# Attention kernel: preparation of the next head one tile earlier, new orders inside the tiles, and a shorter VectorE program

### What does this kernel compute?

```python
q_bits = (np.einsum('bhsd,dk->bhsk', q, proj) > 0)
k_bits = (np.einsum('bhsd,dk->bhsk', k, proj) > 0)
# q_bucket, k_bucket: the six bits as a number
mask = q_bucket[:, :, :, None] == k_bucket[:, :, None, :]
scores = scale * np.matmul(q, k.transpose(0, 1, 3, 2))
scores = np.where(mask, scores, -1000000000.0)
scores = scores - np.max(scores, axis=-1, keepdims=True)
attn = np.exp(scores)
attn = attn / (np.sum(attn, axis=-1, keepdims=True) + 1e-09)
out = np.matmul(attn, v)
```

### What does the change do?

1. TensorE's four transposes of the first group for head h + 2 are in tile 5 of head h, behind the closing; the second and third groups of head h + 1 are in tiles 0 and 1 of head h, the two projections in tiles 2 and 3 (before: transposes in tiles 0, 1, 2, projections in tiles 3 and 4). Head 1 has its first group in tile 0 of head 0. ScalarE's copies and VectorE's bits move with them.
2. TensorE's values come first in tile 0 and before the turn in tile 4; in tile 3 the values come last. ScalarE's group copy in tile 4 comes before the high parts, and its copy of q and k in tile 0 comes behind the exponential.
3. VectorE makes shift and scale of a tile by one instruction with two columns in place of two instructions, and the reciprocals of a head by one pair in tile 2 in place of a pair in each of tiles 2 and 5.

```diff
-        nmx = AR[:, (o := take(12)):o + 12]
-        scl = AR[:, (o := take(12)):o + 12]
-        nbs = AR[:, (o := take(12)):o + 12]
+        NM, SB = (carve(AR, take(24), [12, 2]) for _ in range(2))
...
                 def next_qk():
 
-                    if within(h + 1, 0, NH):
-                        copy_qk(h + 1, 1 - u, t)
+                    if t == NQ - 1 and within(h + 2, 0, NH):
+                        copy_qk(h + 2, u, 0)
+                    if t < 2 and within(h + 1, 0, NH):
+                        copy_qk(h + 1, 1 - u, t + 1)
 
                 if t == 0:
+                    if isinstance(h, int) and h == 0:
+                        copy_qk(1, 1, 0)
+                    exponential()
                     next_qk()
-                    exponential()
                     high_parts()
                 if t == 1:
                     exponential()
                     group_copy()
                     high_parts()
                     next_qk()
-                if t == 2:
-                    exponential()
-                    high_parts()
-                    next_qk()
-                if t in (3, 5):
+                if t in (2, 3):
                     exponential()
                     high_parts()
                 if t == 4:
                     exponential()
+                    group_copy()
                     high_parts()
-                    group_copy()
+                if t == 5:
+                    exponential()
+                    next_qk()
+                    high_parts()
...
+            dve.memset(NM.rearrange("p t c -> p (t c)"), 1.0).then_inc(spare_zero, 1)
...
                         dve.wait_ge(maxed, tau)
-                        dve.tensor_scalar(scl[:, c:c + 1], nmx[:, c:c + 1], MISS / 2, None, ALU.is_lt)
-                        dve.tensor_scalar(nbs[:, c:c + 1], nmx[:, c:c + 1], MISS / 2, nmx[:, c:c + 1], ALU.is_lt, ALU.mult).then_inc(shifts, 1)
+                        dve.scalar_tensor_tensor(out=SB[:, c, :], in0=NM[:, c, 1:2].to_broadcast([P, 2]), scalar=MISS / 2, in1=NM[:, c, :],
+                                                 op0=ALU.is_lt, op1=ALU.mult).then_inc(shifts, 1)
...
-                    c = (1 - u) * NQ + g * GT
-                    dve.tensor_scalar(rden[:, g * GT:(g + 1) * GT], rsum[:, c:c + GT], 1e-9, None, ALU.add).then_inc(recs, 1)
-                    dve.wait_ge(recs, 2 * n + 1)
-                    dve.reciprocal(rrec[:, g * GT:(g + 1) * GT], rden[:, g * GT:(g + 1) * GT]).then_inc(recs, 1)
+                    c = (1 - u) * NQ
+                    dve.wait_ge(probs, NQ * h)
+                    dve.tensor_scalar(rden, rsum[:, c:c + NQ], 1e-9, None, ALU.add).then_inc(recs, 1)
+                    dve.wait_ge(recs, 2 * h - 1)
+                    dve.reciprocal(rrec, rden).then_inc(recs, 1)
...
                 def next_bits():
 
                     if within(h + 1, 0, NH):
-                        bits_of(h + 1, 1 - u, t - 3)
+                        bits_of(h + 1, 1 - u, t - 2)
...
                     scaled_group()
                     maximum()
+                    next_bits()
                 if t == 3:
...
                 if t == 4:
                     shift()
                     low_parts()
-                    next_bits()
                     maximum()
                 if t == 5:
                     shift()
                     low_parts()
-                    reciprocals()
                     scaled_group()
                     maximum()
...
                 def next_head():
 
-                    if within(h + 1, 0, NH):
-                        if t < 3:
-                            transpose_qk(h + 1, 1 - u, t)
+                    if t == NQ - 1 and within(h + 2, 0, NH):
+                        transpose_qk(h + 2, u, 0)
+                    if t < NQ - 1 and within(h + 1, 0, NH):
+                        if t < 2:
+                            transpose_qk(h + 1, 1 - u, t + 1)
                         else:
-                            project(h + 1, 1 - u, t - 3)
+                            project(h + 1, 1 - u, t - 2)
...
                 if t == 0:
+                    values()
+                    if isinstance(h, int) and h == 0:
+                        score()
+                        transpose_qk(1, 1, 0)
+                        next_head()
+                    else:
+                        next_head()
+                        score()
+                    turn()
+                if t == 1:
                     next_head()
-                    score()
-                    turn()
-                    values()
-                if t == 1:
                     score()
                     values()
                     turn()
-                    next_head()
                 if t == 2:
                     score()
                     closing()
...
                 if t == 3:
                     score()
-                    values()
                     next_head()
                     turn()
+                    values()
                 if t == 4:
-                    next_head()
                     score()
+                    values()
                     turn()
-                    values()
                 if t == 5:
                     score()
                     closing()
+                    next_head()
                     turn()
                     values()
```

More of the change, by code:

```diff
@@ L669, in exponential @@
                         need(act, probs_t, 2 * tau - 4)
-                        act.activation(PR[te % 2].rearrange("p (b k) -> p b k", b=2), SP[te % 2][:, :, 0:HALF], ACT.Exp, bias=nbs[:, c:c + 1],
-                                       scale=scl[:, c:c + 1], accum_out=rsum[:, c:c + 1]).then_inc(probs, 1)
+                        act.activation(PR[te % 2].rearrange("p (b k) -> p b k", b=2), SP[te % 2][:, :, 0:HALF], ACT.Exp, bias=SB[:, c, 1:2],
+                                       scale=SB[:, c, 0:1], accum_out=rsum[:, c:c + 1]).then_inc(probs, 1)
                 def high_parts():
@@ L733, in _ @@
                 c = (tile // NQ % 2) * NQ + tile % NQ
-                act.activation(PR[tile % 2].rearrange("p (b k) -> p b k", b=2), SP[tile % 2][:, :, 0:HALF], ACT.Exp, bias=nbs[:, c:c + 1],
-                               scale=scl[:, c:c + 1], accum_out=rsum[:, c:c + 1]).then_inc(probs, 1)
+                act.activation(PR[tile % 2].rearrange("p (b k) -> p b k", b=2), SP[tile % 2][:, :, 0:HALF], ACT.Exp, bias=SB[:, c, 1:2],
+                               scale=SB[:, c, 0:1], accum_out=rsum[:, c:c + 1]).then_inc(probs, 1)
             for n in range(2):
@@ L1010, in scaled_group @@
                         return
-                    dve.wait_ge(recs, 2 * n + 2)
+                    dve.wait_ge(recs, 2 * h)
                     dve.wait_ge(fin, n + 1)
@@ L1024, in maximum @@
                         dve.wait_ge(scores, tau + 1)
-                        dve.tensor_reduce(out=nmx[:, c:c + 1], in_=SP[t % 2][:, :, 0:HALF], axis=AX.XY, op=ALU.max, negate=True).then_inc(maxed, 1)
+                        dve.tensor_reduce(out=NM[:, c, 1:2], in_=SP[t % 2][:, :, 0:HALF], axis=AX.XY, op=ALU.max, negate=True).then_inc(maxed, 1)
                 def next_bits():
                     if within(h + 1, 0, NH):
-                        bits_of(h + 1, 1 - u, t - 3)
+                        bits_of(h + 1, 1 - u, t - 2)
                 if isinstance(h, int) and h == NH - 1:
@@ L1056, in step @@
                     low_parts()
-                    reciprocals()
                     scaled_group()
                     maximum()
+            dve.wait_ge(spare_zero, 2)
             dve.wait_ge(bit_rows, 11)
@@ L1092, in _ @@
                                       PTH[1][:, 3 * b:3 * b + 3, cols].bitcast(f32), ALU.subtract).then_inc(end_lo, 1)
-            n = 4 * (NH - 1)
+            n = 2 * (NH - 1)
             dve.wait_ge(probs, TAU_END)
```

### Where does the old version spend its time?

How to read it: one execution, slowest core, us unless ns; L and a number is a source line. 1 busy time by engine, 2 the same in 40 slices (tenths; PEclk the granted TensorE clock), 3 DMA queues, 4 the chain that set the end, 5 groups by cost and what they waited for, 6 DMA issues and landing times.

```text
span 778.1 us, 13696 instructions
## 1 busy us (share of the span) xinstructions
PE 749.8 (96%) x4312; PEld 670.6 (86%) x4312; DVE 530.9 (68%) x1091; ACT 443.0 (57%) x884; POOL 170.3 (22%) x223
## 2 busy tenths in 40 slices
PE   7999999999999898999999998999999999999995
PEld 5899999999999887899999996888888888888884
DVE  6999989999999887888888885433454334643322
ACT  4787888778788664677777774324343233432310
POOL 8384434544546316100000000000010000010001
PEclk9999999999999996999999999999999999999999
DMA  4252222323221405756666664322333323342001
GB/s 127 73 187 80 70 74 76 81 68 88 71 76 43 137 11 167 249 193 210 215 206 210 213 209 146 97 96 82 115 115 125 106 82 106 115 132 81 1 1 54
DMA packets 66198, 89.27 MB, mean 115 GB/s; under 512 B 6816, under 2 KB 48736, under 8 KB 66144
## 3 DMA queue, kind: packets, MB, share of 16 engines
q1 hardware_dynamic: 62688, 79.15, 33.4%
q0 software_dynamic: 3456, 9.44, 3.6%
HBM read 74.52 MB, written 6.29 MB: 104 GB/s over the span
## 4 chain that ended last, share of the span: by engine, by line
PE 90%; DVE 6%; issue 1%; DMA 1%; ACT 1%; POOL 0%; POOLq 0%; ACTq 0%; DVEq 0%
PE PTP L1561 25%; PE SP L1561 12%; PE OT L1416 8%; PE SP L1384 8%; PE PTP L1573 7%; PE SP L1580 7%; PE PTP L1435 6%; PE PTP L1574 3%; PE SP L1581 3%; PE PRB L1338 3%; PE OT L1401 3%; PE PRB L1313 2%; DVE FR L919 2%; DVE AR L1025 1%; DVE FR L992 1%
## 5 line engine op out<-in xcount | busy, mean ns | idle before, releaser
L932 DVE TENSOR_TENSOR FR<-AR,FR 128x1024 fp32r<-128x1024 f32 (+3 forms) x191 | 180.9, 959 | 154.3 <-ACT FR L753 124.2
L1561 PE MATMUL PTP<-FR 128*128 128x512 f32 x864 | 203.1, 391 | 3.0 <-DVE FR L932 3.0
L1561 PEld LDWEIGHTS PTP<-FR 128*128 128x128 f32 x864 | 163.2, 189 | 37.3 <-issue 3.3
L753 ACT ACTIVATE FR<-AR 128x1024 fp32r<-128x1024 f32 x114 | 118.4, 1053 | 0.2 <-DMA AR<-in_moe_w_a_dram 0.2
L648 POOL DMA_INDIRECT out_dram<-AR x12 | 11.7, 975 | 447.0 <-DVE AR L1280 445.2
L1561 PE MATMUL SP<-FR 128*128 128x512 f32 x432 | 103.6, 389 | 0.0
L684 ACT ACTIVATE FR<-PTP 128x384 fp32r<-128x384 f32 x188 | 82.7, 496 | 31.7 <-PE PTP L1435 31.4
L670 ACT ACTIVATE AR<-SP,AR 128x768 f32<-128x768 f32 x95 | 95.0, 1000 | 7.2 <-DVE AR L982 5.4
L992 DVE TENSOR_TENSOR FR<-PTP,FR 128x384 fp32r<-128x384 f32 x186 | 94.6, 550 | 2.9 <-ACT FR L684 2.3
L1561 PEld LDWEIGHTS SP<-FR 128*128 128x128 f32 x432 | 81.1, 188 | 16.8
L1025 DVE TENSOR_REDUCE AR<-SP 128x1 f32<-128x768 f32 x96 | 91.3, 951 | 5.5 <-PE SP L1384 3.9
(11 more groups left out here) (150 smaller groups left out, 951.2 us busy)
## 6 DMA issues: line engine op xcount, KB each, us to landing
AR<-in_moe_w_dram SPq DMA_DIRECT2D x64, 512.0 KB, 4.3
AR<-in_moe_w_a_dram SPq DMA_DIRECT2D x18, 512.0 KB, 3.4
AR<-in_moe_w_b_dram SPq DMA_DIRECT2D x18, 512.0 KB, 3.4
AR<-in_moe_w_out_dram SPq DMA_DIRECT2D x18, 512.0 KB, 4.3
FR<-FR SPq DMA_DIRECT2D x32, 192.0 KB, 2.7
AR<-in_q_dram SPq DMA_DIRECT2D x16, 192.0 KB, 2.5
AR<-in_k_dram SPq DMA_DIRECT2D x16, 192.0 KB, 2.4
AR<-in_v_dram SPq DMA_DIRECT2D x16, 192.0 KB, 2.4
```

The source lines that it names most:

```text
L753: act.activation(ring(c)[0], RAW[c % NRAW], ACT.Copy).then_inc(chunk_hi, 1)
L932: return dve.tensor_tensor(out, a, b, op)
L1561: ins = pe.matmul(ps, l, r, start=first and m == 0, stop=last and m == 2)
```

### How long did it take before?

| | before |
|---|---|
| median of three runs | 780.58 us |
| the profiled execution: its time | 779.76 us |
| its span | 778.1 us |
| TensorE matmuls busy | 749.8 us (96%) |
| VectorE busy | 530.9 us (68%) |
| ScalarE busy | 443.0 us (57%) |
| GpSimd busy | 170.3 us (22%) |
| the chain that ended last: TensorE, VectorE | 90%, 6% |
| one turn (six transposes of probabilities) in that chain | 0.65 us |
| one score (four products) in that chain | 0.70 us |
| last score of the attention starts | 277.96 us |

### What did the forecast say?

The prediction took TensorE to bound the attention: of about 0.77 us lost per head, 0.5 would be gained after new waits, 7 us over 14 to 15 heads. It forecast 773.5 us, between 769.5 and 778.5.

### Faster or slower?

Change in run time: +1.2%.

The changed kernel takes 790.89 us (median of four runs, 790.05 to 791.1) against 780.85 us of the kernel before, run beside it: a ratio of 1.0125, 95% interval 1.011 to 1.014. It is 10 us slower, where 7 us less were forecast.

The account below looks back on a forecast made before the run.

Parts of the forecast that it names:

- The failed step: VectorE in the attention: loses six small shift and scale instructions and two for reciprocals, an estimated 0.6 to 0.7 us per head.
- TensorE bounds the attention: Attention: TensorE is busy for 100.02 of 101.00 us, and the chain of waits stays on it but for one step per head.
- three places: TensorE inside a head: loses 0.37 us at the second projection, 0.15 at the closing, 0.25 at the values of tile 5.
- 0.5 was forecast: Attention: gain per head left after some new waits of about 0.1 us each; over 14 to 15 heads 7 us.
- What removes the wait at the values of tile 5: Tile 5: one set of reciprocals replaces two, and four transposes (about 0.3 us) come before the turn and values.
- The strongest way to the other side: TensorE waits about 1.0 us per head for ScalarE's copy behind an exponential; loss exceeds gain by 0.25 us, time 784 us.
- the chance of 0.09: Whole kernel: the chance given to the change making it slower; faster by over 0.2% had 0.82, within 0.2% had 0.09.

### Why was the prediction wrong?

Forecast were 773.5 us, 7 less than before; measured were 790.9, 10 more.

**The main cause.** The change replaced two small VectorE instructions per tile, which read one tensor each, by one that reads two tensors from SBUF. While GpSimd executes its splits of q, k, v and of the early weight chunks, this instruction does not finish before GpSimd's operation does: it took 1.13 to 1.20 us instead of 0.16 once in each of twelve heads, and 1.60 to 2.26 us beside four halves of early chunk splits. With the two instructions put back alone, everything else of the change kept, the kernel took 775.3 us instead of 790.9; the kernel before with the one instruction alone took 790.2 us against 781.3; with GpSimd's splits of q and k shortened to a sixth, the held instruction took 0.16 us in the same place. The Trainium skill, "SBUF — State Buffer", section "Who interferes with whom", says that a VectorE instruction with two SBUF inputs contends with a GpSimd instruction that reads SBUF, since its second input comes through the read interface that both share. The traces agree: in each of five pairs read (1.20, 1.60, 2.18, 0.40 and 0.74 us) the ends lie within 0.02 us of each other.

**How it reached the end.** In the changed kernel the hold falls behind VectorE's bits for the first projection, where VectorE had no room. ScalarE idles 2.02 us before its exponential there, against 1.10 us with the two instructions; the low parts come behind the shift in VectorE's order, and TensorE's turn waits 0.71 us for them. A head went from 16.40 us (with the two instructions) to 17.31 us. Over twelve heads that is 12 x 0.91 = 10.9 us of the 16.2 us by which the last score starts later (289.0 against 272.8); the other 5 us fall on the heads at both ends, where the long holds beside the chunk splits are.

**The failed step** is the one that booked the shift as a saving: "VectorE loses six small instructions for shift and scale", put at 0.6 to 0.7 us less VectorE work per head together with the reciprocals. It gave the new form a cost with no row for it, and did not ask what GpSimd does meanwhile. In its place the runs show a loss: the one instruction made the kernel 15.6 us slower in the new orders and 8.9 us slower in the old ones. GpSimd's splits stood in the trace of before, one of them beside a shift:

```profile
205.43 0.82 POOL L534 TENSOR_TENSOR FR<-AR 128x384 fp32r<-128x384 f32 x1
...
205.52 0.15 DVE L981 TENSOR_SCALAR AR<-AR 128x1 f32<-128x1 f32 x1
```

That shift took its usual 0.15 and 0.20 us there, because it was of the other form.

**That TensorE bounds the attention and loses about 0.77 us per head in three places** was right for the kernel before: 0.37 us at the second projection, which waits for VectorE's bits, 0.15 at the closing, and 0.25 at the values of tile 5, which wait for VectorE's scaling. With the two-instruction shift no piece of one head's chain lies outside TensorE, the projections take 0.71 and 0.70 us, the closing 0.63, and a head 16.40 us against 16.85, which is 0.45 recovered where 0.5 was forecast. That kernel took 775.3 us, 6.0 less than before, where 7 less were forecast for the whole change.

**What removes the wait at the values of tile 5** was forecast only in part. The new orders and the single pair of reciprocals were both named, without a share for each. With the orders alone (two shift instructions, two pairs of reciprocals) a head took 16.69 us, 0.16 less than before, and the kernel 1.8 us less: the waits at the second projection and at the closing were gone, but the wait for the scaling grew from 0.25 to 0.33 us and the turns became late (0.85 and 0.72 us where 0.65 is unhindered). The single pair of reciprocals on top of the orders took off 0.29 us more per head and 4.2 us in all.

**The strongest way to the other side**, TensorE waiting a microsecond in every head for ScalarE's copy of q and k behind the exponential, did not happen: over the whole changed kernel TensorE waited 1.4 us for these copies, in two waits. The slower outcome came by a way that was not among those considered, and the chance of 0.09 for it was too small for a sum whose VectorE side rested on an instruction not in the trace.

### What carries over to other kernels?

Fewer instructions on an engine is a saving only if the new form costs what the old ones did while its neighbours work. Before two one-input VectorE instructions are fused into one with two SBUF inputs, look in the trace for GpSimd work that overlaps them. If the result is waited for, keep the one-input forms; putting GpSimd's long operations elsewhere is another way, which no run here tried. A symptom to look for after such a change: fewer instructions, more busy time, and a maximum far above the median in the durations of one line. The idle time of an engine off the critical path is a poor one: with the two instructions put back ScalarE still waited 39.5 us for the shift, and the kernel was faster than before.

### What did the runs show of the hardware?

- A per-partition scalar read from SBUF did not act as a second tensor here: the second of the two instructions reads a column and a scalar column, and its longest of 95 was 208 ns, GpSimd's splits beside it included. Nor did the low parts, with one input in PSUM and one in SBUF, ever slow down: 186 of them took 540 to 559 ns in the changed kernel, two of them from 212.00 to 213.02 us beside a split from 212.02 to 213.02.
- The recorded starts do not tell which engine is held. The instruction of 1.20 us starts at 210.76 us, 0.34 us ahead of the recorded start of GpSimd's split at 211.10, and yet it was the one held; so it went in all of the twelve heads. With the split cut to a sixth it starts 0.33 us ahead (199.41 and 199.74) and is not held. The Trainium skill, "SBUF — State Buffer", section "Who interferes with whom", says "Issue order, not op shape, decides who blocks." By the recorded starts these cases go the other way; where GpSimd's start is recorded first (shifts at 46.07 and 274.09 us in the changed kernel, at 202.05 and 210.69 us in the kernel before with the one instruction) they agree. Why VectorE was held although its recorded start is the earlier one stays open.
- GpSimd's issue of a DMA did not hold the instruction by itself: one at 199.41 us, inside an issue of 198.91 to 199.72, took 0.16 us in the kernel with the short splits.
